# The last v asked for earlier, the zeros stored ahead of w1, and four PSUM banks for the first product of the first expert

### What does this kernel compute?

```python
# q, k, v: (2, 8, 768, 64)
k_sum = k.reshape(B, H, nb, 32, D).max(axis=3);  v_sum = v.reshape(B, H, nb, 32, D).mean(axis=3)
scores_l = where(|i - j| < 16, scale * q @ k^T, -1e9)
scores_s = scale * q @ k_sum^T + log(32)
a = softmax(concat([scores_l, scores_s]))
x = (a @ concat([v, v_sum])) as rows (1536, 512)
# w_gate: (512, 8), w1: (8, 512, 1024), w2: (8, 1024, 512), capacity 384
logits = x @ w_gate;  expert_idx = argmax(logits);  gate_w = softmax(logits)[expert_idx]
disp[e, n] = the n-th row of x that chose e (up to capacity)
h = maximum(disp @ w1, 0);  y = h @ w2
out[i] = gate_w[i] * y[expert_idx[i], pos[i]]   # rows over capacity stay zero
```

### What does the change do?

Four edits. SyncE asks for the last v right behind the last q, ahead of the windows of the pair before and of the store of the first batch's rows. The store of zeros over the whole output is asked for right behind the last v windows, ahead of w1 of the first expert, instead of behind its w2. The first expert's first product uses four PSUM banks: the high-high and high-low parts of four groups run first, with the token table between them, and the low-high parts after. On VectorE the choice of the second batch goes ahead of the third w1 subtraction, and the fourth subtraction, the first `h_low` and the gates go behind the slot tokens.

```diff
--- before.py
+++ after.py
@@ -235,6 +235,7 @@
             h_ps = [ps(f"h_ps{i}", [P, 512]) for i in range(2)]
             y_ps = [ps(f"y_ps{i}", [P, 512]) for i in range(3)]
             early_ps = [h_ps[1], x_ps[2], y_ps[0]]
+            early_h_ps = [x_ps[0], x_ps[1], h_ps[0], h_ps[1]]
 
 
             q_loaded = [sem(f"q_loaded{i}") for i in range(2)]
@@ -421,6 +422,9 @@
                     load_v(sp, p - 1)
                     sp.wait_ge(q_turned, 2 * p - 2)
                     load_q(sp, p)
+                    if p == PAIRS - 1:
+                        sp.wait_ge(v_folded, 3 * p - 5)
+                        load_v(sp, p)
                     if p >= 3:
                         sp.wait_ge(pv_done, 2 * p - 4)
                     load_windows(sp, p - 1)
@@ -429,10 +433,10 @@
                         sp.dma_start(rows[:, 0:TB, :], x_tok[0][:]).then_inc(early_x_stored, 16)
                     if p == 2:
                         sp.dma_start(wg[:, :, 0:E], w_gate.rearrange("(c p) e -> p c e", p=P)).then_inc(wg_loaded, 16)
-                sp.wait_ge(v_folded, 3 * PAIRS - 8)
-                load_v(sp, PAIRS - 1)
                 sp.wait_ge(pv_done, STEPS - 4)
                 load_windows(sp, PAIRS - 1)
+                sp.dma_start(out.rearrange("(p z) d -> p z d", p=P), zeros[:].unsqueeze(1).to_broadcast([P, N // P, DM])
+                             ).then_inc(out_zeroed, 16)
 
                 sp.wait_ge(first_ready, 1)
                 e = first_of(sp)
@@ -447,8 +451,6 @@
                     sp.dma_start(rows[:, tiles, DM - P:DM], x_tok[1][:, mine, DM - P:DM]).then_inc(x_stored, 16)
                 for c in range(W2_PARTS):
                     load_w2(sp, e, c)
-                sp.dma_start(out.rearrange("(p z) d -> p z d", p=P), zeros[:].unsqueeze(1).to_broadcast([P, N // P, DM])
-                             ).then_inc(out_zeroed, 16)
                 sp.wait_ge(x_stored, 16 * X_STORES)
 
 
@@ -863,9 +865,10 @@
                 exps_of_logits(1)
 
                 def up(i, again):
+                    banks = h_ps if again else early_h_ps
                     for g in range(FC):
                         act.wait_ge(h_done, i * FC + g + 1)
-                        act.activation(h_hi[:, g, :], h_ps[g % 2][:, 0:CAP], ACT.Relu).then_inc(h_hi_done, 1)
+                        act.activation(h_hi[:, g, :], banks[g % len(banks)][:, 0:CAP], ACT.Relu).then_inc(h_hi_done, 1)
                         if g % 2 == 0:
                             split_w2(i, g // 2, again)
 
@@ -1030,15 +1033,15 @@
                                           x_hi[:, :, j * P:(j + 1) * P].bitcast(F32), ALU.subtract
                                           ).then_inc(x_split, 1)
 
-                def h_low(i, g):
+                def h_low(i, g, banks):
                     dve.wait_ge(h_hi_done, i * FC + g + 1)
-                    dve.scalar_tensor_tensor(out=h_lo[:, g, :], in0=h_ps[g % 2][:, 0:CAP], scalar=0.0,
+                    dve.scalar_tensor_tensor(out=h_lo[:, g, :], in0=banks[g % len(banks)][:, 0:CAP], scalar=0.0,
                                              in1=h_hi[:, g, :].bitcast(F32), op0=ALU.max, op1=ALU.subtract
                                              ).then_inc(h_split, 1)
 
                 def up(i):
                     for g in range(FC):
-                        h_low(i, g)
+                        h_low(i, g, h_ps)
                         if g % 2 == 0:
                             split_w2(i, g // 2)
                 copy_first_q()
@@ -1097,11 +1100,9 @@
                 dve.wait_ge(x_turned, LAST + 1)
                 dve.tensor_copy(x_t[1][:, DC - 1, UNIT_T + P:S], score_ps[1][:, 0:2 * P]).then_inc(x_rest_copied, 1)
                 split_x(0, early_ps, [2])
-                split_w1(0, [2])
                 dve.wait_ge(lg_done, 2)
                 choose(1, lg_of(prob_ps[1]))
-                gates()
-                split_w1(0, [3])
+                split_w1(0, [2])
 
                 dve.wait_ge(queue_done, 2)
                 queue = queue_in(prob_ps[1][:, P:])
@@ -1112,7 +1113,6 @@
                 steps_done[0] += 1
                 dve.wait_ge(position_ready, 2)
                 hots(range(TB, NT))
-                h_low(0, 0)
 
                 dve.wait_ge(chain, steps_done[0])
                 link(dve.tensor_tensor_scan(rank[:], one_row[:], used[:], 0.0, ALU.mult, ALU.add))
@@ -1127,10 +1127,14 @@
                 dve.wait_ge(token_table_done, 1)
                 slots_of(out_ps, slot_token, slots_ready)
 
+                split_w1(0, [3])
+                h_low(0, 0, early_h_ps)
+                h_low(0, 1, early_h_ps)
+                gates()
                 dve.wait_ge(x_stored, 16 * X_STORES)
                 split_w2(0, 0)
-                for g in range(1, FC):
-                    h_low(0, g)
+                for g in range(2, FC):
+                    h_low(0, g, early_h_ps)
                     if g % 2 == 0:
                         split_w2(0, g // 2)
                     if g == GATE_GROUP:
@@ -1390,11 +1394,11 @@
                         queue_of(prob_ps[0], 0)
 
 
-                def up_part(g, order, first, last):
+                def up_part(bank, g, order, first, last):
                     products = ((w1_hi, x_hi), (w1_lo, x_hi), (w1_hi, x_lo))
                     for at, (k, c) in enumerate(order):
                         a, b = products[k]
-                        done = pe.matmul(h_ps[g % 2][:, 0:CAP], a[:, c, g * P:(g + 1) * P], b[:, c, :],
+                        done = pe.matmul(bank[:, 0:CAP], a[:, c, g * P:(g + 1) * P], b[:, c, :],
                                          start=first and at == 0, stop=last and at == len(order) - 1)
                     if last:
                         done.then_inc(h_done, 1)
@@ -1409,14 +1413,14 @@
                             pe.wait_ge(x_hi_done, i * CJ + CJ)
                             for c in range(DC):
                                 pe.wait_ge(w1_hi_done, i * DC + c + 1)
-                                up_part(g, HI[c:c + 1], c == 0, False)
+                                up_part(h_ps[g % 2], g, HI[c:c + 1], c == 0, False)
                             for c in range(DC):
                                 pe.wait_ge(w1_split, i * DC - DC // 2 + c + 1)
-                                up_part(g, W_LO[c:c + 1], False, False)
+                                up_part(h_ps[g % 2], g, W_LO[c:c + 1], False, False)
                             pe.wait_ge(x_split, i * CJ + CJ)
-                            up_part(g, X_LO, False, True)
+                            up_part(h_ps[g % 2], g, X_LO, False, True)
                         else:
-                            up_part(g, ALL_PARTS, True, True)
+                            up_part(h_ps[g % 2], g, ALL_PARTS, True, True)
 
                 def down(i):
                     for j in range(CJ):
@@ -1462,23 +1466,29 @@
 
                 pe.wait_ge(x_hi_done, CJ)
                 pe.wait_ge(w1_hi_done, DC)
-                up_part(0, HI, True, False)
+                up_part(early_h_ps[0], 0, HI, True, False)
                 pe.wait_ge(x_split, CJ)
-                up_part(0, X_LO, False, False)
+                up_part(early_h_ps[0], 0, X_LO, False, False)
                 queue_of(prob_ps[1][:, P:], 1)
-                up_part(1, HI + X_LO, True, False)
+                up_part(early_h_ps[1], 1, HI + X_LO, True, False)
                 token_table(out_ps, range(0, TB), NT)
+                up_part(early_h_ps[2], 2, HI + X_LO, True, False)
+                token_table(out_ps, range(TB, NT), NT).then_inc(token_table_done, 1)
+                up_part(early_h_ps[3], 3, HI + X_LO, True, False)
                 pe.wait_ge(early_w1_split, DC // 2)
-                pe.wait_ge(w1_split, DC // 2)
-                up_part(0, W_LO, False, True)
-                up_part(1, W_LO, False, True)
-                token_table(out_ps, range(TB, NT), NT).then_inc(token_table_done, 1)
-                for g in range(2, FC):
-                    pe.wait_ge(h_split, g - 1)
-                    up_part(g, ALL_PARTS, True, True)
+                up_part(early_h_ps[0], 0, W_LO[0:DC // 2], False, False)
+                for n in range(DC // 2):
+                    pe.wait_ge(w1_split, n + 1)
+                    up_part(early_h_ps[0], 0, W_LO[DC // 2 + n:DC // 2 + n + 1], False, n == DC // 2 - 1)
+                for g in range(1, len(early_h_ps)):
+                    up_part(early_h_ps[g], g, W_LO, False, True)
+                for g in range(len(early_h_ps), FC):
+                    pe.wait_ge(h_split, g - len(early_h_ps) + 1)
+                    up_part(early_h_ps[g % len(early_h_ps)], g, ALL_PARTS, True, True)
                     if g == GATE_GROUP:
                         gate_table(prob_ps[0])
 
+                pe.wait_ge(h_split, FC - 2)
                 pe.wait_ge(gates_set, 1)
                 pe.wait_ge(list_ready, 1)
                 last_place = last_expert(pe)
```

### What did one profiled run look like?

One profiled execution on the slowest core, in us unless ns is written; L12 is line 12 of the kernel. 1 busy time (PEld: TensorE's weight loads), 2 busy tenths in 40 slices (PEclk: granted clock), 3 DMA queues, 4 the chain that ended last, 5 costly groups with the idle time before them and its releaser, 6 DMA issues.

```text
span 208.9 us, 5010 instructions
## 1 busy us (share of the span) xinstructions
PE 187.9 (90%) x1784; PEld 160.5 (77%) x1784; DVE 117.8 (56%) x255; ACT 104.6 (50%) x238; POOL 85.2 (41%) x165
## 2 busy tenths in 40 slices
PE   0599999999999979699899799999999999999960
PEld 0477778787777757488799688899988899998850
DVE  3537988898977996579846580045594015640000
ACT  2356779898776943960633661135492134431110
POOL 6447954767555575950074002154002127100112
PEclk9999999999999997999999999999999999999995
DMA  5799988999897936999999907618421013200111
GB/s 151 200 206 234 217 154 239 190 205 217 176 263 212 280 65 208 333 380 334 403 398 402 349 15 260 246 58 310 135 100 43 38 38 106 77 3 0 50 50 50
DMA packets 35061, 38.62 MB, mean 185 GB/s; under 512 B 20128, under 2 KB 23712, under 8 KB 35040
## 3 DMA queue, kind: packets, MB, share of 16 engines
q1 hardware_dynamic: 33152, 32.44, 56.1%
q0 software_dynamic: 1680, 5.51, 7.2%
q10 hardware_dynamic: 208, 0.39, 0.6%
HBM read 29.68 MB, written 8.65 MB: 183 GB/s over the span
## 4 chain that ended last, share of the span: by engine, by line
PE 71%; DMA 10%; POOL 7%; issue 5%; SPq 3%; DVE 3%; POOLq 1%; ACT 1%
PE y_ps L1431 24%; PE h_ps L1397 18%; PE out_ps L1217 5%; PE score_ps L1187 5%; DMA qn<-in_q 4%; PE prob_ps L1201 4%; DMA vn<-in_v 4%; PE score_ps L1176 3%; PE turn_ps L1157 2%; PE turn_ps L1224 2%; POOL xg L166 2%; PE turn_ps L1164 2%; PE x_ps L1289 2%; DMA out<-y,scatter_idx 1%; PE turn_ps L1170 1%
## 5 line engine op out<-in xcount | busy, mean ns | idle before, releaser
L718 POOL DMA_INDIRECT out<-y,scatter_idx x9 | 9.1, 1007 | 66.4 <-ACT y L877 66.4
L1035 DVE SCALAR_TENSOR_TENSOR h_lo<-h_ps,h_hi 128x384 fp32r<-128x384 f32 x24 | 13.2, 554 | 39.5 <-ACT h_hi L868 39.5
L1397 PE MATMUL h_ps<-x_hi,w_hi 128*128 128x384 f32 x96 | 30.7, 340 | 0.9 <-DVE h_lo L1035 0.8
L1397 PE MATMUL h_ps<-x_lo,w_hi 128*128 128x384 f32 x96 | 30.2, 335 | 0.0
L1397 PE MATMUL h_ps<-x_hi,w_lo 128*128 128x384 f32 x96 | 30.1, 336 | 0.0
L1431 PE MATMUL y_ps<-w_hi,h_hi 128*128 128x512 f32 x72 | 28.2, 391 | 0.0
L1431 PE MATMUL y_ps<-w_hi,h_lo 128*128 128x512 f32 x72 | 28.1, 390 | 0.0
L1431 PE MATMUL y_ps<-w_lo,h_hi 128*128 128x512 f32 x72 | 28.1, 390 | 0.0
L781 ACT ACTIVATE prob<-score_ps,nmax 128x118 f32<-128x118 f32 x96 | 25.5, 362 | 3.5 <-DVE nmax L933 3.5
L868 ACT ACTIVATE h_hi<-h_ps 128x384 fp32r<-128x384 f32 x24 | 11.8, 492 | 30.7 <-PE h_ps L1397 30.7
L877 ACT ACTIVATE y<-y_ps,gate_now 128x512 f32<-128x512 f32 x9 | 6.2, 690 | 35.5 <-PE y_ps L1431 35.5
(11 more groups left out here) (188 smaller groups left out, 347.7 us busy)
## 6 DMA issues: line engine op xcount, KB each, us to landing
w_raw<-in_moe_w SPq DMA_DIRECT2D x24, 512.0 KB, 7.7
qn<-in_q SPq DMA_DIRECT2D x8, 384.0 KB, 5.7
vn<-in_v SPq DMA_DIRECT2D x8, 384.0 KB, 5.4
out<-zeros SPq DMA_DIRECT2D x1, 3072.0 KB, 16.1
vwin<-in_v SPq DMA_DIRECT2D x16, 176.0 KB
kn<-in_k SPq DMA_DIRECT2D x7, 384.0 KB, 4.1
x_rows<-x_tok SPq DMA_DIRECT2D x1, 1536.0 KB, 7.2
vwin<-in_v SPq DMA_DIRECT2D x16, 82.5 KB
```

What stands on the lines that cost most here:

```text
L1035: dve.scalar_tensor_tensor(out=h_lo[:, g, :], in0=h_ps[g % 2][:, 0:CAP], scalar=0.0, in1=h_hi[:, g, :].bitcast(F32), op0=ALU.max, op1=ALU. ...
L1397: done = pe.matmul(h_ps[g % 2][:, 0:CAP], a[:, c, g * P:(g + 1) * P], b[:, c, :], start=first and at == 0, stop=last and at == len(order) - 1)
```

### How fast was the old version?

| what | us |
|---|---|
| median of 3 runs | 211.34 |
| the profiled execution's own time | 210.61 |
| its span in the profile | 208.9 |
| TensorE matmuls busy | 187.9 (90%) |
| VectorE, ScalarE, GpSimd busy | 117.8, 104.6, 85.2 |
| last v tile: asked for, landed | 65.31, 73.30 |
| GpSimd's three folds of that v | 73.37 to 76.23 |
| the six `hot` tiles on VectorE, early batch and second batch | 3.13 and 1.47 |
| w1 of the first expert asked for on SyncE's queue | 79.00 to 80.97 |
| `out<-zeros` (3072 KB) asked for | 93.23 |
| VectorE's choice of the second batch | 94.60 to 95.88 |
| first product of the first expert on TensorE | 94.11 to 115.68 |
| TensorE's wait for h_lo in it | 0.85 |
| granted TensorE clock, 79 to 84 us | 0.77 |

### What was expected?

TensorE is busiest, but a chain through ScalarE's w1 splits, the choice, slots and second expert's gather sets the end; +2.0 (w1 behind zeros) - 1.35 (four banks, choice first) = +0.65 us, 212.0 us, range 209.4 to 213.9.

### Faster or slower?

Run time went up by 2.8%.

The changed kernel took 217.38 us (median of 4 runs, 216.58 to 218.45); the kernel before took 211.56 us beside it. The ratio is 1.0275, 95% interval 1.022 to 1.0329: slower by 5.8 us, where +0.65 us was forecast.

A forecast was written before the change was run, and what follows sets the result against it.

The forecast's parts named there:

- The order of the queue: SyncE's queue before the first expert: it serves in order, so the four w1 tiles, 2.1 MB, come behind the zeros, 3.1 MB.
- ScalarE's w1 splits as the chain that sets the end: Around the change, ScalarE must split four w1 tiles before gathered rows and last logits; choice, slots and second expert's gather follow.
- The size of the delay: Last w1 tile: 6.0 MB from about 76 us at 408 GB/s, 14.8 us, landing about 91; choice about 2.0 us late.
- The clock: TensorE before the choice: a longer pause could also cost clock, which fell to 0.77 earlier after a pause; not in sum.
- The four banks and the choice first: From the logits to the slot tokens, TensorE and VectorE lose about 1.35 us less, and this reaches the end.
- The earlier v: Last v asked for earlier: frees GpSimd and VectorE 1.5 us sooner, but the wait for w1 swallows it.

### Why was the prediction wrong: the delay was seen and priced too low?

**The main cause.** The store of 3.1 MB of zeros, asked for 2 us ahead of w1 on the same queue, held up the four w1 tiles on which ScalarE, in program order, stands before it turns to the last logits. The last w1 tile was split (rounded to its high part) at 93.97 us instead of 88.95, and VectorE's choice of experts for the second batch, the slot tokens (which token sits in which slot of an expert) and the second expert's gather followed. The store moved alone in the old kernel made it 3.3% slower (219.35 us); the change with the store alone put back was 2.1% faster than the kernel before (ratio 0.979, interval 0.9696 to 0.9885; median 209.03 us beside 212.46).

**The order of the queue: right.** The prediction took it that w1 waits behind the zeros. It did, and by bytes: with half of the zeros ahead the last split came 5.6 us sooner after the asking (14.16 us instead of 19.74). It also took ScalarE's w1 splits as the chain that sets the end; before, that chain ran through the last v, GpSimd's gather and TensorE, and w1 had at least 0.28 us to spare. The zeros made w1 the chain. The Trainium skill, "DMA: Bandwidth & Descriptors", section "Queues, rings and completion order", says that each DMA engine takes the descriptors of one queue in ring order and alternates packet by packet between queues. The traces agree as far as they go: the zeros landed 11.6 us after the asking, at 85.8, ScalarE could start on the first w1 tile at 88.21, and GpSimd's gather, on another queue, moved beside them, though more slowly than before (10.1 us from asking to landing instead of 7.3, medians of three).

**The size of the delay: the step that failed.** The prediction counted 6.0 MB at 408 GB/s from 76 us, 14.8 us, so w1 at about 91 and the choice 2.0 us late. Between 76.2 and 93.95 us the trace has 6.57 MB at a mean of 370 GB/s, 17.75 us:

```profile
GB/s 374 374 378 383 411 378 374 392 411 374 378 388 365 392 355 198 152 203 185 356 415 406 415 416 434 425 415 378 388 406 397 406 379 369 388 335 387 405 406 405
DMA packets 2759, 6.57 MB, mean 370 GB/s; under 512 B 140, under 2 KB 641, under 8 KB 2758
```

The rate taken was that of a full stretch of the old profile; here it fell to between 152 and 203 GB/s for some 2 us around 83.5 us. And half a megabyte more than counted passed. On the same queue only transfers asked for behind w1 are left for it, first the store of 1152 KB of rows (80.77 us); that it was this store was not tested. With half of the zeros ahead, 4.32 MB passed in the like stretch (77.5 to 89.65 us): 2.25 MB less, of which the zeros left out are 1.57. The term measured +5.0 us instead of +2.0.

**The clock: named, but not priced.** The prediction said that a longer pause could cost clock and put nothing for it in the sum. TensorE stood still for 2.58 us before the last logits, after three waits of 0.22 to 0.66 us, and its granted clock in 100 to 106 us was 0.58, a mixture of 1.2 and 2.4 GHz; the first products of four matmuls took 1.63 and 1.48 us. Before, they took:

```profile
94.11 0.95 PE L1397 MATMUL h_ps<-x_hi,w_hi 128*128 128x384 f32 x4
94.90 0.88 PE L1397 MATMUL h_ps<-x_lo,w_hi 128*128 128x384 f32 x4
```

From the choice to the slot tokens the changed kernel needed 8.84 us, and 6.23 us with the store put back: 2.6 us. Matmuls put in the pause, with results that nobody reads, brought 1.2 us of that back in the trace and the ratio to the kernel before down from 1.0275 to 1.0107. But the pause is not the whole cause: with half of the zeros ahead TensorE waited only 0.43 us there, and the same two products still took 1.46 and 1.48 us. How much of the 2.6 us the pause alone brings stays open.

**The four banks and the choice first: right.** Forecast at 1.35 us from the logits to the slot tokens; measured, with the store put back, 1.1 us from the choice to the slot tokens, 7.34 to 6.23, and about 0.3 us between the last logits and the choice, since one w1 subtraction no longer stands there.

**The earlier v: right that it brings nothing, for a reason half seen.** It freed GpSimd and VectorE, and TensorE's last but one `values` step (the attention's product with v) began at 84.06 instead of 85.77. The prediction had the wait for w1 swallow that. With the store put back that wait is gone, and still the last `values` step began at 88.63, against 88.75 before. The first row is of the kernel before, the other two of the one with the store put back:

```profile
85.77 0.92 PE L1217 MATMUL out_ps<-vwin,prob_t 118*64 118x65 f32 x24 [2.07 <-POOL vwin L545]
84.09 1.05 PE L1221 MATMUL out_ps<-vwin,prob_t 118*64 118x65 f32 x24 [2.85 <-POOL vwin L547]
88.63 0.92 PE L1221 MATMUL out_ps<-vwin,prob_t 118*64 118x65 f32 x24
```

There TensorE had been busy for only 2.24 of the 5 us up to 84, the granted clock of the next 5 us was 0.66, and the way from the one step to the other took 4.54 us instead of 2.98: the gain went into slower matmuls. No run has the earlier v alone.

The sum that the traces give: +5.0 for w1, -0.4 to the choice, +1.5 to the slot tokens (-1.1 for the order, +2.6 for the clock), and -0.1 for the rest, 6.0 us of span. The forecast had +2.0 and -1.35, and nothing for the clock.

### What carries over to other kernels?

An idle stretch of the transfer engines is room for as many bytes as fit before the next load that somebody waits for: here 3.1 MB were put in a gap with 2 us to go; half of it cost no more than the runs can tell (ratio 0.9865 with half ahead, 0.979 with none, and the intervals overlap). Price a queue by what passes in the stretch in question, other queues' traffic and slow patches counted in, not by its best rate. And where TensorE's waits grow by some microseconds, put a lower clock into the sum as a term with a range, not beside it: here it was 2.6 of the 6 us.

### What was not expected of the hardware?

VectorE's six `hot` tiles of the early batch took 3.13 us before and 1.46 us after, the same instructions on the same shapes. Before, GpSimd's three folds of v (1.27, 0.85 and 0.58 us) ran beside them, and three of the six tiles took 1.30, 0.78 and 0.51 us, the other three 0.31 or 0.32; after, the folds were done and only short operations on one row ran. All four kernels with the earlier v show 1.46 or 1.47 us, and the old kernel with the zeros alone moved, which keeps the late v, 2.83. The Trainium skill, "SBUF — State Buffer", section "SBUF: two separate sides", describes a pair of ports that GpSimd and VectorE, for some of its instructions, can only hold in turn. The rows fit that, but no run here shows that it was these ports.

And the clock did not follow the last pause alone. With the pause before the logits filled it held for the first product (0.94 us) and was low in the third (1.63 us instead of 0.96). A wait of 2.85 us at the same place, for the sums of v, was followed by a granted clock of 0.63 with the store put back (84 to 88.6 us) and of 1.00 with half of the zeros ahead (85.3 to 90 us); in the latter it fell only later, to 0.55 in 94.2 to 97.4. What decides when it falls, no run here shows.
